# Attention probabilities turned in 32x32 blocks by VectorE and ScalarE, and attention steps respaced

### What is the reference?

```python
q_c, k_c, v_c = (a.reshape(8, 8, 9, 64, 64) for a in (q, k, v))      # batch, head, chunk, 64, 64
scores = (q_c @ k_c.transpose(0, 1, 2, 4, 3)) / np.sqrt(64)
attn = np.exp(scores - scores.max(-1, keepdims=True))
attn = attn / (attn.sum(-1, keepdims=True) + 1e-09)
x = (attn @ v_c)                                  # attention within chunks of 64; x becomes [8, 576, 512]
h = np.maximum(x @ w_in, 0.0)
u, v = h[..., :512], h[..., 512:]
v_n = (v - mean(v)) / np.sqrt(var(v) + 1e-06)
v_s = np.einsum('ts,bsd->btd', w_spatial, v_n) + b_spatial[None, :, None]
x = (u * v_s) @ w_out
u = x + (x.transpose(0, 2, 1) @ U @ V).transpose(0, 2, 1)
out = u + np.maximum(u @ w_ch1, 0.0) @ w_ch2      # w_ch1 [512, 2048], w_ch2 [2048, 512]
```

### Which lines change?

The four transposes of a tile on TensorE go. VectorE transposes the normalised probabilities in blocks of 32x32 into a new buffer, `blocks`, right after normalising. ScalarE copies all of `blocks` to `pt_sb`, which puts the diagonal blocks of each 64x64 in place, and then overwrites the off-diagonal ones by four copies that move them to the neighbouring 32 partitions. The rows of v are loaded in another arrangement, by four DMAs of a tile and not three, and the values matmuls take their operands accordingly, as many as before. `spread_evenly` lays the attention groups among the u, spatial and y products by their matmul columns; before, they stood among spatial and y products by the count of steps.

```diff
-    return [g for g in groups if g]
+    return groups
+COLUMNS_OF = {"u": GN * 12, "spatial": HS * (3 * KC + 2), "y": DM * 12, "gate": 0}
+def spread_evenly(products, groups):
+    total = sum(COLUMNS_OF[stage] for stage, _ in products)
+    steps, done, n = [], 0, 0
+    for product in products:
+        while n < len(groups) and n * total <= done * len(groups):
+            steps += groups[n]
+            n += 1
+        steps.append(product)
+        done += COLUMNS_OF[product[0]]
+    return steps + [s for g in groups[n:] for s in g]
 def pair_steps():
-    return U + spread(SPATIAL + Y, attention_groups()) + v_steps()
+    return spread_evenly(U + SPATIAL + Y, attention_groups()) + v_steps()
...
+                for c in range(2):
+                    for e in range(2):
+                        rows, other = slice(c * CH, (c + 1) * CH), slice(e * CH, (e + 1) * CH)
+                        sp.dma_start(dst[rows, :, e], src[other, :, c]).then_inc(v_landed[t % 3], 16)
...
                     act.wait_ge(turn_done, n + 1)
                     if not (isinstance(m, int) and n == 0):
                         act.wait_ge(values_done, n)
-                    nc.scalar.copy(pt_sb[:], ps[:, 6]).then_inc(turn_copied, 1)
+                    nc.scalar.copy(pt_sb[:], blocks[:]).then_inc(turn_based, 1)
+                    act.wait_ge(turn_based, n + 1)
+                    for c in range(2):
+                        for x in range(2):
+                            rows = slice(c * CH + x * HB, c * CH + (x + 1) * HB)
+                            other = slice(c * CH + (1 - x) * HB, c * CH + (2 - x) * HB)
+                            last = nc.scalar.copy(pt_sb[rows, :, :, 1 - x], blocks[other, :, :, x])
+                    last.then_inc(turn_copied, 1)
...
                                             ALU.mult).then_inc(probs_done, 1)
+                    dve.wait_ge(probs_done, n + 1)
+                    if not (first and n == 0):
+                        dve.wait_ge(turn_copied, n)
+                    nc.vector.transpose(blocks[:].rearrange("p h e b q -> p (h e b q)"),
+                                        p_sb[:, t % 2].rearrange("p h e k -> p (h e k)")).then_inc(turn_done, 1)
...
-                elif step == "turn":
-                    if first and t == 0:
-                        pe.wait_ge(ident_ready, 1)
-                    pe.wait_ge(probs_done, n + 1)
-                    if not (first and n == 0):
-                        pe.wait_ge(x_lo, n)
-                    for h in range(KC):
-                        last = nc.tensor.transpose(ps[:, 6, h * P:(h + 1) * P],
-                                                   p_sb[:, t % 2, h].rearrange("p e k -> p (e k)"), ident[:])
-                    last.then_inc(turn_done, 1)
                 elif step == "values":
-                    pe.wait_ge(v_landed[t % 3], 48 * (3 * m + t // 3 + 1))
+                    pe.wait_ge(v_landed[t % 3], 64 * (3 * m + t // 3 + 1))
...
-                                out_rows, rows = slice(e * CH, (e + 1) * CH), slice((e ^ c) * CH, (e ^ c) * CH + CH)
-                                cols = slice(h * P + c * CH, h * P + (c + 1) * CH)
-                                last = nc.tensor.matmul(x_ps[out_rows, c, h], v[rows, h, c], pt_sb[rows, cols],
+                                out_rows, rows = slice(e * CH, (e + 1) * CH), slice(c * CH, (c + 1) * CH)
+                                last = nc.tensor.matmul(x_ps[out_rows, c, h], v[rows, h, e], pt_sb[rows, h, e ^ c],
                                                         start=True, stop=True)
```

More of the change, by code:

```diff
@@ L31 @@
 CH = 64
+HB = CH // 2
 PAIRS = B // 2
@@ L50 @@
 ITEMS = 7
-ARENA = 212000
+ARENA = 212480
 EPS_LN = 1e-6
@@ L360, in program @@
         p_sb = put("p_sb", [P, 2, KC, 2, CH], F32)
-        pt_sb = put("pt_sb", [P, DM], F32)
+        pt_sb = put("pt_sb", [P, KC, 2, 2, HB], F32)
+        blocks = put("blocks", [P, KC, 2, 2, HB], F32)
         ident = put("ident", [P, P], F32)
@@ L403, in program @@
         lv_rem = put("lv_rem", [P, 2, P], F32R)
-        lu_raw = put("lu_raw", [P, KC + 1, R], F32)
+        lu_raw = put("lu_raw", [P, KC + 1, R], F32, place["blocks"])
         lv_raw = put("lv_raw", [P, S], F32, place["zx_h"])
@@ L447, in program @@
             scores_done max_done shift_done exp_done sum_done sume_done recip_done probs_done turn_done turn_copied
-            values_done x_hi x_lo
+            turn_based values_done x_hi x_lo
             v_done v_relu v_stat v_aggr v_vare v_rstd v_norm v_hi v_lo u_done u_relu
@@ L473, in program @@
          scores_done, max_done, shift_done, exp_done, sum_done, sume_done, recip_done, probs_done, turn_done, turn_copied,
-         values_done, x_hi, x_lo,
+         turn_based, values_done, x_hi, x_lo,
          v_done, v_relu, v_stat, v_aggr, v_vare, v_rstd, v_norm, v_hi, v_lo, u_done, u_relu,
@@ L503, in load_v @@
                 src = qkv[m, t, :, 2].rearrange("p (h c d) -> p h c d", h=KC, c=2)
[L504 to L508, removed]
+                dst = v_in[:, t % 3].rearrange("p (h e d) -> p h e d", h=KC, e=2)
+                for c in range(2):
+                    for e in range(2):
+                        rows, other = slice(c * CH, (c + 1) * CH), slice(e * CH, (e + 1) * CH)
+                        sp.dma_start(dst[rows, :, e], src[other, :, c]).then_inc(v_landed[t % 3], 16)
             load_qk(0, 0)
@@ L1247, in attention @@
                     pe.sem_inc(pe_waited, 1)
-                    v = v_in[:, t % 3].rearrange("p (h c d) -> p h c d", h=KC, c=2)
+                    v = v_in[:, t % 3].rearrange("p (h e d) -> p h e d", h=KC, e=2)
                     for h in range(KC):
@@ L1331, in run @@
                         last.then_inc(y_done, 1)
-                    elif step in ("scores", "turn", "values"):
+                    elif step in ("scores", "values"):
                         attention(m, step, a)
@@ L1478, in acc_free @@
                     pe.wait_ge(drained_1, 4 * (b - 1 - NB) + tiles)
+            pe.wait_ge(ident_ready, 1)
             run(None, 0, first_steps())
```

### What does the profiler show before the change?

The page is one execution under the profiler, slowest core; times in us unless marked ns, Lnnn a source line. Parts: engine busy times, 40 slices in busy tenths (PEclk is TensorE's granted clock), DMA queues, the critical chain, the costliest instruction groups (busy, mean ns, idle before and its releaser), DMA issues.

```text
span 1324.3 us, 25209 instructions
## 1 busy us (share of the span) xinstructions
PE 1296.7 (98%) x9792; PEld 1161.9 (88%) x9792; DVE 691.7 (52%) x1213; ACT 556.4 (42%) x1147; POOL 251.8 (19%) x333
## 2 busy tenths in 40 slices
PE   6999999999999999999999999999999999999998
PEld 4898899888988997899889889998989999999997
DVE  7759246824863455755545644543643443434434
ACT  4533333423333435655545545444633333333332
POOL 5412111210221145500000000003920111001110
PEclk9999999999999999999999999999999999999999
DMA  9224302420431149444455435327623553245521
GB/s 317 65 74 127 121 1 73 129 88 2 112 97 44 42 134 312 157 176 175 136 191 203 152 132 191 140 82 276 235 83 156 207 207 121 102 192 207 196 90 49
DMA packets 107537, 185.20 MB, mean 140 GB/s; under 512 B 46432, under 2 KB 54752, under 8 KB 107168
## 3 DMA queue, kind: packets, MB, share of 16 engines
q1 hardware_dynamic: 96624, 148.19, 33.2%
q0 software_dynamic: 10800, 35.40, 7.1%
HBM read 112.77 MB, written 70.78 MB: 139 GB/s over the span
## 4 chain that ended last, share of the span: by engine, by line
PE 91%; DVE 4%; ACT 1%; DMA 1%; issue 1%; POOL 1%; SPq 0%; DVEq 0%; ACTq 0%
PE ps L1212 20%; PE ps L1213 19%; PE ps L1214 19%; PE ps L1394 9%; PE ps L1393 9%; PE ps L1392 9%; PE ps L1254 1%; PE ps L1229 1%; DMA qk_in<-in_qkv 1%; PE ps L1239 1%; PE ps L1383 1%; PE ps L1371 1%; POOL c1w L724 1%; PE ps L1314 1%; PE ps L1356 1%
## 5 line engine op out<-in xcount | busy, mean ns | idle before, releaser
L1392 PE MATMUL ps<-u_items,c1w 128*128 128x256 f32 x848 | 240.4, 283 | 1.2 <-POOL c1w L724 1.2
L1394 PE MATMUL ps<-u_items,c1w 128*128 128x256 f32 x848 | 240.4, 284 | 0.0
L1393 PE MATMUL ps<-u_items,c1w 128*128 128x256 f32 x848 | 240.3, 283 | 0.0
L1212 PE MATMUL ps<-c,hid 128*128 128x512 f32 x576 | 228.9, 397 | 0.0
L1213 PE MATMUL ps<-c,hid 128*128 128x512 f32 x576 | 227.2, 394 | 0.0
L1214 PE MATMUL ps<-c,hid 128*128 128x512 f32 x576 | 224.5, 390 | 0.0
L1147 DVE TENSOR_TENSOR prods<-prods 128x512 f32<-128x512 f32 x72 | 52.3, 727 | 266.5 <-ACT prods L957 266.5
L1392 PEld LDWEIGHTS ps<-u_items,c1w 128*128 128x128 f32 x848 | 162.2, 191 | 11.7 <-POOL c1w L724 1.6
L1393 PEld LDWEIGHTS ps<-u_items,c1w 128*128 128x128 f32 x848 | 162.2, 191 | 9.2
L1394 PEld LDWEIGHTS ps<-u_items,c1w 128*128 128x128 f32 x848 | 162.2, 191 | 0.0
L1214 PEld LDWEIGHTS ps<-c,hid 128*128 128x128 f32 x576 | 108.3, 188 | 24.9
(11 more groups left out here) (145 smaller groups left out, 2789.8 us busy)
## 6 DMA issues: line engine op xcount, KB each, us to landing
items_d<-u_items SPq DMA_DIRECT2D x63, 512.0 KB, 3.5
u_items<-items_d SPq DMA_DIRECT2D x43, 512.0 KB, 9.2
qk_in<-in_qkv SPq DMA_DIRECT2D x36, 512.0 KB, 4.0
late_items<-items_d SPq DMA_DIRECT2D x20, 512.0 KB, 11.7
zx_raw<-x SPq DMA_DIRECT2D x36, 256.0 KB, 3.3
xu<-x SPq DMA_DIRECT2D x36, 256.0 KB, 2.9
u_d<-xu SPq DMA_DIRECT2D x36, 256.0 KB, 3.3
part_d<-o_sb POOLq DMA_DIRECT2D x36, 256.0 KB, 2.7
```

The costliest lines, as they stand in the source:

```text
L1212: nc.tensor.matmul(outs, lh, rh, start=first, stop=False)
L1392: nc.tensor.matmul(o, hi, u[:, 0, c], start=first and c == 0, stop=False, skip_group_check=True)
L1393: nc.tensor.matmul(o, hi, u[:, 1, c], start=False, stop=False, skip_group_check=True)
L1394: last = nc.tensor.matmul(o, lo, u[:, 0, c], start=False, stop=stop and c == 1, skip_group_check=True)
```

### How long did it take before?

| | |
|---|---|
| time, median of three | 1325.02 us |
| the profiled execution's own time, and its span | 1325.99 us, 1324.3 us |
| TensorE busy | 1296.7 us (98%) |
| VectorE busy | 691.7 us (52%) |
| ScalarE busy | 556.4 us (42%) |
| GpSimd busy | 251.8 us (19%) |
| chain that ended last | PE 91%, DVE 4%, ACT 1%, DMA 1% |
| turns (L1239) | 144 transposes, four to a tile, from 10.2 to 397.1 us |
| two successive turns in the first stage | start at 41.42 and 48.42 us |
| granted TensorE clock in the windows looked at | 1.00 |

### Did it help?

Run time went up by 0.51%.

The changed kernel takes 1331.84 us, the median of six runs (1330.95 to 1333.98), against 1325.58 us for the kernel before, measured beside it. The ratio is 1.0051, with a 95% interval of 1.0041 to 1.0061: it is slower by half a per cent, where a gain of 0.6% was forecast. The profiled execution took 1330.95 us, its span is 1329.3 us.

What follows compares the result with a forecast made beforehand. The prediction took TensorE to bound the kernel almost everywhere, with VectorE the limit in the first stage. It summed 1325 - 13 (loop) + 5 (first stage) to about 1317 us, range 1304 to 1329 us in 8 cases of 10.

Steps and rivals of the forecast that it cites:

- A turn costs TensorE 0.75 us, 27 us in all: TensorE, every attention tile: removing 36 turns at 0.75 us each gives back at most 27 us.
- Of the loop's 6.75 us a pass some 4 remain, 12 to 13 us: Loop: of 6.75 us that nine turns cost a pair, some 4 are gained; 12 to 13 us over three pairs.
- the spacing relieves VectorE: Spatial part of a pair, VectorE busy 28.97 of 30 us: steps move to u and y products, each step longer.
- ScalarE's four extra copies take 1.5 us, the transpose 0.54 to 0.7 us: Per tile: four 256-element ScalarE copies at 378 ns, estimated 1.5 us; VectorE's block transpose, 0.54 to 0.7 us.
- The first stage costs about 5 us: First stage: VectorE becomes the limit through added work and waits for copies; nine turns save nothing, about 5 us charged.
- the 7.0 us for a tile: First stage: one attention tile every 7.0 us, with VectorE busy 9.14 of 10 us.
- The strongest way to the other side: Both stages held up, transposes slow or waiting, loop's gain gone, start loses 10 us: about 1333 us; slower had chance 0.25.

### Why was the prediction wrong?

**The main cause.** The change is slower because the first stage, where attention and projections of the first pair run together, became 14.05 us longer (79.29 to 93.34 us), while the loop became only 7.64 us shorter (371.10 to 363.46 us). Most of the 14 us comes from the place of ScalarE's copies in its list, which closes a ring between VectorE and ScalarE. The block transpose may not overwrite the single `blocks` buffer before ScalarE's copies of the tile before; these stand in ScalarE's list behind exp, a weight rounding and a relu; and exp waits for VectorE steps that stand behind the last transpose. With the copies put ahead of exp, and no other change, the first stage ended at 83.92 us, 9.4 us earlier, and the kernel took 1321.4 us, 0.25% faster than before. Of the 9.4 us, 6.0 are shorter rounds of the ring, and the rest is the last tile's copies, which no longer stand behind other work. Another 2.1 us is the fourth load of v for each tile: the kernel before with that alone ended its first stage at 81.38 us. The remaining 2.5 us were not isolated; VectorE's 0.71 us more for each tile is a candidate.

**"A turn costs TensorE 0.75 us, 27 us in all": mis-sized, by about two.** The tile chosen for this stood in the first stage, and its turn also waited for VectorE. In the loop of the kernel before, TensorE's timeline (start us, us, engine, line) reads:

```profile
217.99 0.29 PE L1314 MATMUL ps<-ws_l,stack 128*128 128x288 f32 x1
218.12 0.60 PE L1239 MATMUL ps<-ident,p_sb 128*128 128x128 f32 x4
218.48 0.38 PE L1212 MATMUL ps<-ws_h,vg_h 128*128 128x288 f32 x1
```

Four transposes move the next product by 0.36 us, and all 27 turns of the loop with only the new spacing show 0.35 or 0.36 us. 36 turns without waits are 13 us. In the tile that was read, too, the next product starts 0.38 us after the turn, at 41.42 and 41.80 us; the other 0.37 us passed before the turn began. The reason stood beside it in the row, "0.21 <-DVE xT". Such a wait need not go with the instruction that waits: with the copies ahead of exp, the values product waited 2.0 us for the same VectorE step in the first stage, where the turns had waited 2.6 us.

**"Of the loop's 6.75 us a pass some 4 remain, 12 to 13 us": 7.6 us, and hardly from the turn.** With the old turn and only the new spacing the three passes took 364.12 us, with the whole change 363.46. The turn itself gained 0.7 us, little more than the 0.4 us by which the changed loop came out shorter when it stood elsewhere in the code (363.04). The account closes: 27 turns at 0.36 us are 9.7 us saved, and TensorE's waits in the passes are 10.7 us in the changed kernel against 1.7 us with spacing alone, 9.0 us lost. Of the 10.7 us, 9.2 are 15 waits of the values product, each of which ends 0.09 to 0.15 us after the last of ScalarE's five copies; the other 1.5 us are pauses behind the loop's jump, as the 1.7 us are. Under the old spacing the new turn even cost 4.5 us (375.64 against 371.10). That the spacing relieves VectorE was foreseen rightly: in the 30 us that start 10.7 us behind the first stage it went from 28.97 to 26.48 us busy, and with the new turn under the old spacing it was 29.14.

**"ScalarE's four extra copies take 1.5 us, the transpose 0.54 to 0.7 us": right, or nearly.** They took 1.64 us (4 at 403 ns) and 0.711 us. The instructions were priced well; what failed was the price of the waits around them.

**"The first stage costs about 5 us": 14 us.** The prediction named the wait for the copies, but charged it as work on a full engine. VectorE was not full afterwards, at 10.55 of 15 us from 60 to 75 us. A ring is priced by walking it round once, through every instruction that stands ahead in the in-order lists. The eight rounds of the stage took 60.57 us, 7.6 us each, against 51.37 us, 6.4 us each, between the same turns before; the 7.0 us for a tile, which the prediction took from two turns, is one of the longest of the stage before. With the copies ahead of exp VectorE did become nearly full (9.54 of 10 us from 50 to 60 us), and the stage then cost 4.6 us. That is near the 5 us, but 2.1 us of it are the fourth load, which the prediction did not price. And the pauses cost twice: behind a 3.3 us wait of TensorE the products from 39.73 us on started 0.43 us apart where 0.23 is usual, and the granted clock was 0.85 from 40 to 50 us and 0.89 from 60 to 75 us.

**The strongest way to the other side** was put at 1333 us, with both stages held up, by slow transposes or by waits for the copies in the in-order lists, and 10 us or so lost at the start. The time came near it, and the waits for the copies were indeed what cost the most. But the loop was not slower than before: it gained 7.64 us, nearly all by the spacing, and the start lost 14.

### What carries over to other kernels?

When work moves to another engine, place it in that engine's in-order list before pricing it: with one buffer between the two engines, the list positions decide the period, and a reorder of the list can be worth more than the work moved (9.4 us here in the first stage, where nine turns at 0.36 us are 3.2 us). Price an instruction from a tile in which it waits for nothing. When a change has two parts, the four corners of old and new tell which part pays: here the spacing gave 7.0 us of the loop's 7.6, and the turn that it was made for gave 0.7.

### What did the runs show of the hardware?

- Where a loop lies among TensorE's instructions can cost microseconds: behind each jump back 0.9 us and 2.0 to 2.25 us of pause in one kernel, with the lower clock after it (granted 0.51 from 203.5 to 207.0 us), 9.6 us over two passes beside the same loop behind 70 more instructions (372.62 against 363.04 us). That code loading is the cause is inferred from the place, behind the jump and absent in the pass entered without one. The Trainium skill's page "Runtime: NRT & Kernel Launch", section "Instruction fetch mechanics", says that a taken branch breaks the sequential prefetch and can force a fetch before execution goes on; the place of the pauses of 0.9 and 2.0 us, behind the jump, fits that, but no run here shows a fetch.
- 70 semaphore increments put TensorE's first scores at 11.79 us instead of 4.93. As padding they are not free: 6.9 us over 70 is an estimated 98 ns each, and more if a part of them ran while TensorE would have waited for its first load.
- A ScalarE copy of 32 partitions with 256 elements each took 403 ns, a ScalarE cast of 128 partitions with 256 elements each, also from SBUF, 406 ns in the changed kernel (`hid<-prods`): fewer partitions saved next to nothing.
- VectorE's block transpose of 128x512 took 0.711 us; TensorE's four transposes of the same tile took 0.60 us and moved the next product by 0.36 us. The Trainium skill's page "VectorE: DVE Perf Modes", section "Rules for kernel authors", calls the VectorE transpose the fastest for 32x32 blocks; no run here turns 32x32 blocks alone, and for whole 64x64 blocks of 4-byte data, which need the copies as well, the turn by VectorE and ScalarE gained 0.7 us in the loop and lost 4.5 us under the old spacing.
